# Second MLP's output weights: one load per product into two places, in place of halves into four

## What was changed

A product's weights come in one load for the high part and one for the low part, 1 MiB each, in place of two of 512 KB each. They go into one of two places (`weights_at`), each as large as two of the four before. A load for product k from 2 on waits until the units of product k-2 are used; before, half h waited until the two units of half h-4 were used. TensorE waits once a product instead of twice. The loads of tokens follow two at a time behind the load of a product.

```diff
-        def half_at(h):
-            return (h + 2) % 4
-        def half_loads(s, h):
-            return 32 * ((4 if half_at(h) >= 2 else 3) * s + h // 4 + 1)
+        def weights_at(k):
+            return (k + 1) % 2
+        def weight_loads(s, k):
+            return 32 * ((4 if weights_at(k) else 3) * s + k // 2 + 1)
...
-            def load_half(s, h):
-                if h >= 4:
-                    sp.wait_ge(unit_used, 2 * (UNITS * s + 2 * (h - 4) + 2))
-                elif h >= 2:
+            def load_weights(s, k):
+                if k >= 2:
+                    sp.wait_ge(unit_used, 2 * (UNITS * s + QUADS * (k - 1)))
+                elif k == 1:
                     sp.wait_ge(product_ready, 7 * (PAIRS * s + 7))
                 elif s == 0:
                     sp.wait_ge(y_step, FT * GROUPS)
                 else:
-                    sp.wait_ge(unit_used, 2 * (UNITS * (s - 1) + 2 * (HALVES - 2 + h) + 2))
-                b, words = WEIGHT_OF[OUT_ORDER[h // 2]], PAIRS * BLOCK // 2
-                at, r = h % 2 * words, half_at(h)
+                    sp.wait_ge(unit_used, 2 * UNITS * s)
+                b, words, r = WEIGHT_OF[OUT_ORDER[k]], PAIRS * BLOCK, weights_at(k)
...
-                sp.dma_start(w_hi[:, 1, r * words:(r + 1) * words].bitcast(f32), s_hi[b, :, at:at + words]).then_inc(half_loaded[r], 16)
-                sp.dma_start(w_lo[:, 1, r * words:(r + 1) * words].bitcast(f32), s_lo[b, :, at:at + words]).then_inc(half_loaded[r], 16)
+                sp.dma_start(w_hi[:, 1, r * words:(r + 1) * words].bitcast(f32), s_hi[b]).then_inc(weights_loaded[r], 16)
+                sp.dma_start(w_lo[:, 1, r * words:(r + 1) * words].bitcast(f32), s_lo[b]).then_inc(weights_loaded[r], 16)
...
-                load_half(s, 0)
-                load_half(s, 1)
+                load_weights(s, 0)
...
-                load_half(s, 2)
-                load_half(s, 3)
+                load_weights(s, 1)
...
-                for h in range(4, HALVES):
-                    load_half(s, h)
-                    if more and h - 4 < 7:
-                        sp.wait_ge(product_ready, 7 * (n + PAIRS))
-                        load_tokens(s + 1, RUN_ORDER[h - 4])
-                    if h == 9:
+                for k in range(2, 7):
+                    load_weights(s, k)
+                    if more:
+                        for i in RUN_ORDER[2 * k - 4:2 * k - 2]:
+                            sp.wait_ge(product_ready, 7 * (n + PAIRS))
+                            load_tokens(s + 1, i)
+                    if k == 4:
                         store_out(s, (0, 0), 1)
...
-                if q % 2 == 0:
-                    h = 2 * k + q // 2
-                    pe.wait_ge(half_loaded[half_at(h)], half_loads(s, h))
                 if q == 0:
+                    pe.wait_ge(weights_loaded[weights_at(k)], weight_loads(s, k))
```

More of the change, by code:

```diff
@@ L58 @@
 UNITS = 7 * QUADS
-HALVES = 14
 DT = KT
@@ L338, in build @@
         token_loaded = [sem(f"token_loaded{i}") for i in range(7)]
-        half_loaded = [sem(f"half_loaded{r}") for r in range(4)]
+        weights_loaded = [sem(f"weights_loaded{r}") for r in range(2)]
         product_ready, part_kept, sums_taken = sem("product_ready"), sem("part_kept"), sem("sums_taken")
@@ L1376, in out_unit @@
                     for h in range(2):
-                        at = half_at(2 * k + q // 2) * PAIRS * BLOCK // 2 + (2 * (q % 2) + h) * BLOCK + d * P
+                        at = weights_at(k) * PAIRS * BLOCK + (2 * q + h) * BLOCK + d * P
                         cols = slice(h * HALF_TOKENS, (h + 1) * HALF_TOKENS)
```

## What the kernel has to compute

```python
x = chunked_attention(q, k, v)                 # 2304 tokens x 512
h = x @ w_in;  x = (h - tanh(h)) @ w_out       # first MLP, d_ff 2048
h = x @ w2_in                                  # second MLP, 512 -> 2048
sp = np.where(h > 20.0, h, np.log1p(np.exp(np.minimum(h, 20.0))))
out = (h * np.tanh(sp)) @ w2_out               # 2048 -> 512
```

## The kernel as it stood

| what | value |
|---|---|
| time, median of 3 | 790.72 us (790.70 to 790.75) |
| profiled execution: time, span | 790.70 us, 788.9 us |
| granted TensorE clock, mean | 0.999 |
| TensorE matmul (PE) busy | 780.0 us, 99% of the span |
| VectorE, ScalarE, GpSimd busy | 479.3, 374.8, 206.9 us |
| moved by DMA | 140.58 MB, 178 GB/s over the span |
| `s_hi` to `w_hi`, 42 issues of 512 KB | 6.1 us median from issue to landing |
| `s_lo` to `w_lo`, 42 issues of 512 KB | 7.4 us median from issue to landing |
| `t_hi`, `t_lo` loads, 18 issues of 384 KB each | 6.6 and 7.9 us |

### One profiled run, no edit

One profiled execution on the slowest core, in us unless ns is written; L12 is line 12 of the kernel. 1 busy time (PEld: TensorE's weight loads), 2 busy tenths in 40 slices (PEclk: granted clock), 3 DMA queues, 4 the chain that ended last, 5 costly groups with the idle time before them and its releaser, 6 DMA issues. The chain is left out here.

```text
span 788.9 us, 13122 instructions
## 1 busy us (share of the span) xinstructions
PE 780.0 (99%) x5132; PEld 724.5 (92%) x5132; DVE 479.3 (61%) x689; ACT 374.8 (48%) x607; POOL 206.9 (26%) x271
## 2 busy tenths in 40 slices
PE   7999999999999999999999999999999999999998
PEld 6999999988888888888888999999999999999998
DVE  5776655564455554445542686886466886465874
ACT  4544434433333433333332677544577544567533
POOL 2421254403222143303340453102332102341000
PEclk9999999999999999999999999999999999999999
DMA  7653266532443353312453756896424796423683
GB/s 268 204 184 92 97 199 199 192 117 98 173 161 116 111 165 118 118 43 81 164 196 121 266 170 213 308 410 266 154 77 153 283 405 261 143 81 108 214 274 126
DMA packets 50956, 140.58 MB, mean 178 GB/s; under 512 B 7504, under 2 KB 15440, under 8 KB 50896
## 3 DMA queue, kind: packets, MB, share of 16 engines
q1 hardware_dynamic: 39648, 96.75, 35.4%
q0 software_dynamic: 11104, 42.74, 15.7%
q10 hardware_dynamic: 144, 0.26, 0.1%
HBM read 99.88 MB, written 35.91 MB: 172 GB/s over the span
## 5 line engine op out<-in xcount | busy, mean ns | idle before, releaser
L930 DVE TENSOR_TENSOR pool_words<-psum,pool_words 128x512 f32<-128x512 f32 (+1 forms) x80 | 50.5, 632 | 112.7 <-ACT pool_words L663 112.7
L1248 PE MATMUL psum<-g_hi,w_lo 128*128 128x512 f32 (+1 forms) x320 | 117.5, 367 | 0.0
L1246 PE MATMUL psum<-g_hi,w_hi 128*128 128x512 f32 (+1 forms) x320 | 117.5, 367 | 0.0
L1247 PE MATMUL psum<-g_lo,w_hi 128*128 128x512 f32 (+1 forms) x320 | 117.5, 367 | 0.0
L1233 PE MATMUL psum<-x_hi,w_hi 128*128 128x512 f32 (+1 forms) x300 | 111.9, 373 | 0.0
L1235 PE MATMUL psum<-x_hi,w_lo 128*128 128x512 f32 (+1 forms) x300 | 110.3, 368 | 0.0
L1234 PE MATMUL psum<-x_lo,w_hi 128*128 128x512 f32 (+1 forms) x300 | 110.2, 367 | 0.0
L663 ACT ACTIVATE pool_words<-psum 128x512 f32<-128x512 f32 (+1 forms) x80 | 44.3, 553 | 134.4 <-PE psum L1235 126.5
L1343 PE MATMUL psum<-w_hi 128*128 128x384 f32 x288 | 96.5, 335 | 0.8 <-DVE pool_words L1045 0.5
L1345 PE MATMUL psum<-w_hi,w_lo 128*128 128x384 f32 x288 | 96.2, 334 | 0.0
L1344 PE MATMUL psum<-w_lo,w_hi 128*128 128x384 f32 x288 | 96.2, 334 | 0.0
(11 more groups left out here) (152 smaller groups left out, 1563.2 us busy)
## 6 DMA issues: line engine op xcount, KB each, us to landing
w_hi<-s_hi SPq DMA_DIRECT2D x42, 512.0 KB, 6.1
w_lo<-s_lo SPq DMA_DIRECT2D x42, 512.0 KB, 7.4
w_hi<-t_hi SPq DMA_DIRECT2D x18, 384.0 KB, 6.6
w_lo<-t_lo SPq DMA_DIRECT2D x18, 384.0 KB, 7.9
w_hi_words<-w SPq DMA_DIRECT2D x11, 512.0 KB, 3.5
w_lo_words<-w SPq DMA_DIRECT2D x11, 512.0 KB, 3.6
pool_words<-qT SPq DMA_DIRECT2D x18, 256.0 KB, 4.3
pool_words<-v SPq DMA_DIRECT2D x18, 256.0 KB, 3.9
```

The source lines that it names most:

```text
L1246: pe.matmul(ps, w_hi[:, 1, cols], g_hi[:, s, here], start=f == 0, stop=False)
L1247: pe.matmul(ps, w_hi[:, 1, cols], g_lo[:, s, here], start=False, stop=False)
L1248: mm = pe.matmul(ps, w_lo[:, 1, cols], g_hi[:, s, here], start=False, stop=f == FT - 1)
```

## Timing with the edit

Run time went up by 1.2%.

| | before | after |
|---|---|---|
| time, median of 4 | 790.74 us (790.70 to 791.56) | 799.56 us (798.80 to 802.51) |
| ratio | | 1.0116, 95% interval 1.0104 to 1.0128 |
| profiled execution: time, span | 790.70, 788.9 us | 800.12, 798.3 us |
| TensorE matmul busy | 780.0 us | 782.3 us |

A forecast was written before the change was run, and what follows sets the result against it. It took TensorE as the bound, with the DMA engines also full at 407 GB/s. Waits of 2 x 2.4 us in the first two passes plus 1.0 in the last gave about 5.5 us, so 796.2 us, range 791.5 to 802.

The forecast's parts named there:

- A lag that grows from product to product, 2.4 us a pass in passes 0 and 1: First two passes' output stage: 3.67 MB asked per 8.32 us against 3.39 MB moved; TensorE loses about 2.4 us a pass.
- The 2.5 us that the sum adds for a load to start: First two passes, up to product 5's load: 33.2 us for 13.5 MB and some 2.5 us to start, against 33.3 us.
- The load for product 6 has less in front of it and should be in time: First two passes, output stage: product 6's weights have less traffic ahead and should land without a wait.
- Last pass: five loads, each 0.1 to 0.5 us too late: Last pass, no tokens: 2.1 MB lands in 8.4 to 8.8 us against 8.32 us; five loads lose 0.5 to 2.5 us.
- the sum had 1.0: The last pass's term in the total, 1.0 us, from a range of 0.5 to 2.5 us for five late loads.
- 8 KB rows land quicker and the backlog never forms: Weight loads: 8 KB rows instead of 4 KB land 2.1 MB under 8 us, time stays 790.7 us; within 0.2% chance 0.16.
- TensorE has no idle time in which to win the waits back: TensorE, busy all of the stretch: waits for late weights cannot be recovered elsewhere, so they add fully to the time.

The follow-up runs named there:

- the second profile of the changed kernel: The changed kernel measured once more with nothing altered, on the same chip as the run without tokens: 799.64 us, ratio 1.0112.
- the kernel with the tokens first: Changed kernel with three of seven token blocks issued at the output stage's start, one behind each load for products 2 to 5: 795.36 us.

## Review

### Why the time rose by 8.8 us, and where the prediction was off

The prediction was 796.2 us (791.5 to 802), slower with a chance of 0.80; measured were 799.56 us against 790.74. The direction and the mechanism in the first two passes were right. The size was 5.5 us where 8.8 were measured, and the step on the last pass was wrong.

**The main cause** is that the output weights of a product have one product of TensorE's work to land in, 8.3 us, instead of 12.5, and that in the first two passes the next pass's token blocks fill the DMA engines at that time (412 GB/s, with the engines' share at 1.03). In those passes the low parts that TensorE waited for took 8.9 to 11.1 us from their issue, and TensorE stood for 6.2 us there and for 0.9 us in the last pass. With the token loads left out, the loss of output stage 0 went from 3.1 to 0.1 us and that of pass 1 from 3.4 to 0.2; the whole kernel took 795.11 us instead of 799.64, as the start and the last pass lost 3.2 us all the same. Both halves of the timing count: with TensorE waiting for both halves at a product's start alone, the kernel took 8.2 us more, with the loads issued a unit pair later alone 5.3 us more, and with both, in transfers of 512 KB, 13.2 us more.

**"A lag that grows from product to product, 2.4 us a pass in passes 0 and 1"**: right in kind, too small in size. It was worked out from bytes at 407 GB/s in the order of issue, so that product k's weights wait only for what was issued before them. Measured were 3.1 and 3.4 us, 6.5 instead of 4.8. The 2.5 us that the sum adds for a load to start rests on no row of the kernel before; a 512 KB load of raw weights landed in 3.5 us in the median there and after, and at 407 GB/s 1.3 us of that is the bytes, so some 2.2 us is what the profile supports. What comes behind a load can also count: with the tokens of passes 1 and 2 left out, the low part of product 4 had a 384 KB store issued right behind it and took 7.5, 7.6 and 9.8 us in the three passes, against 6.8 to 7.0 us for the loads with nothing beside them. No run left the store out. The Trainium skill, "DMA: Bandwidth & Descriptors", section "Two DMAs through the same engine are not ordered", says that descriptors of one queue start in order on an engine but are pipelined, and that nothing orders transfers across the sixteen engines. This trace agrees: in pass 0 after the change the tokens issued at 528.78 landed after 10.4 us, at 539.2, just ahead of the low part issued before them at 528.24, at 539.3.

**"The load for product 6 has less in front of it and should be in time"**, said of the first two passes: right. In pass 0 its low part landed at 546.87 and TensorE, which had begun product 5 at 539.47, did not stand again.

**"Last pass: five loads, each 0.1 to 0.5 us too late"**: wrong, the step that failed. It estimated 8.4 to 8.8 us for 2.1 MB in two transfers from four of 512 KB in the kernel before (9.3 us), which had two stores still landing beside them (issued at 551.50 and 552.54, landed at 553.4 and 554.5). Two of 1 MiB took less: issued at 743.79 and 744.44, the last landed at 751.34, 7.6 us after the first issue, and so did not make TensorE wait. The same bytes took 8.2 us in four transfers in the kernel with both timings and small transfers (771.36 to 779.57). So products 2 and 3 did not wait, and only the three loads with something beside them were late. The pass lost 1.6 us, and that the sum had 1.0 is in part luck. TensorE stood for 0.69 us at product 4, whose low part took 8.5 us with a 384 KB store issued behind it; product 5 began some 0.2 us late, as its low part took 8.7 us with that store still landing at its issue; and TensorE stood for 0.25 us at product 6, whose low part took 8.3 us with nothing else on the SyncE queue. Another queue did move something in that window, one packet of 16 KB of instructions:

```profile
q8 instruction: 1, 0.02, 0.7%
...
w_lo<-s_lo SPq DMA_DIRECT2D x1, 1024.0 KB, 8.3
```

The same packet is there in the second profile of the changed kernel (8.3 us) and in the kernel with the tokens first (8.2 us), 5.7 to 5.8 us after the low part's issue. Without the tokens it came 6.3 us after the issue, and the low part took 6.8 us. No run was made to test this, so it is the likely cause and not a shown one.

**"8 KB rows land quicker and the backlog never forms"**, the way to no slowdown: the first half is true and the second not. The larger transfers give back 4.6 us of 13.2, but in the first two passes the engines still carry 2.1 MB of weights and 1.57 MB of tokens a product.

**"TensorE has no idle time in which to win the waits back"**: nearly right. At the end of passes 0 and 1 the kernel before has a wait of 0.2 us for VectorE, which is gone after the change, and each of these passes wins back 0.5 us by it. Against that, a wait costs some 0.25 us more than its length: matmuls start 0.17 us apart, but around the wait of 1.64 us the starts are 1.98 and then 0.25 us apart, 1.89 us lost. So 7.2 us of waits, 1.7 us for these seven restarts and 0.2 us at product 5 of the last pass, less 1.0 us won back, are the 8.1 us of the passes.

**Not in the prediction**: the granted clock. Executions of the changed kernel at a full clock took 799.0 and 799.4 us, and at 0.995 they took 802.5 and 803.1; but one at 0.996 took 799.4 as well, so the mean clock alone does not give the time. In the profiled runs the clock fell once after a wait, one of 2.76 us, and otherwise in the first 20 us, where the code is unchanged, or after the end of the matmuls. How much of the 802.5 and 803.1 us is due to waits stays open.

### What to carry to other kernels

When loads are made coarser, count for each one the time from the moment its place comes free to the moment its first byte is needed: two places of double size lose lead at both ends, as the first half is issued later and the second half needed earlier. Compare that time with the landing measured under the traffic that runs beside the load, not with bytes over bandwidth, and leave room for what runs beside it by chance: here a load took 7.3 us of 8.3 in the best case, and the late ones of the last pass had a store or an instruction packet beside them. Look for transfers that could go in an earlier, emptier stretch: moving three of seven token blocks to the front halved the loss. Larger transfers are still cheaper by themselves, so with enough places they might be worth having; that was not tried.

### What the runs showed of the hardware

- Fewer and larger transfers with twice the row length (8 KB instead of 4 KB a partition) cost less engine time for the same bytes: the queue took 4% less for all of its 96.75 MB, of which the output weights are 44 MB. Alone on the engines, 2.1 MB landed 7.6 us after the first issue in two transfers and 8.2 us in four.
- A load with a store issued behind it on the same queue landed later, in all three passes of the kernel without token loads: 6.8 to 7.0 us for the low part with nothing beside it, 7.5, 7.6 and 9.8 us with a store of 384 KB issued 0.6 to 1.1 us behind it. With a load of 512 KB behind it, it took 8.2 us once and 6.9 once.
- The 8.2 us had a 16 KB packet of the instruction queue beside it and the 6.9 us had none. The same packet stands beside three other loads, 5.7 to 5.8 us after their issue, that took 8.2 to 8.3 us with nothing else there. That it delays them was not tested.
- An idle time of 2.76 us of TensorE was followed by a stretch at a granted clock of 0.50, and its pass lost 4.1 us; two waits of 2.0 us in two other kernels (both timings with 512 KB transfers, and without token loads) were followed by none.
